# Halved further tiles, regrouped router logits, and layer one's evictions ahead of single weight splits

**Trace summary.** How to read it: one execution, slowest core, us unless ns; L and a number is a source line. 1 busy time by engine, 2 the same in 40 slices (tenths; PEclk the granted TensorE clock), 3 DMA queues, 4 the chain that set the end, 5 groups by cost and what they waited for, 6 DMA issues and landing times.

```text
span 830.6 us, 13938 instructions
## 1 busy us (share of the span) xinstructions
PE 772.3 (93%) x5298; PEld 631.1 (76%) x5298; DVE 496.0 (60%) x860; ACT 408.8 (49%) x675; POOL 247.8 (30%) x237
## 2 busy tenths in 40 slices
PE   7999999999994998999999837999999999999996
PEld 6667666666662986888888627879799897989795
DVE  6988878788877775556666166525164462536121
ACT  5887777788786354444554133324153351525110
POOL 4000000000000434333333004555555483737341
PEclk9999999999998899999999977999999999999999
DMA  5527212320004676677676504626274573445111
GB/s 184 204 77 248 64 47 101 100 84 22 27 27 152 216 244 210 206 235 234 227 232 216 179 1 123 211 91 218 80 241 152 179 241 129 151 148 175 42 40 39
DMA packets 48552, 120.37 MB, mean 145 GB/s; under 512 B 9682, under 2 KB 11752, under 8 KB 48208
## 3 DMA queue, kind: packets, MB, share of 16 engines
q1 hardware_dynamic: 35320, 87.19, 31.3%
q0 software_dynamic: 10496, 25.53, 9.4%
q10 hardware_dynamic: 2648, 6.43, 2.1%
HBM read 104.09 MB, written 16.61 MB: 145 GB/s over the span
## 4 chain that ended last, share of the span: by engine, by line
PE 81%; DVE 7%; ACT 5%; DMA 4%; issue 1%; SPq 0%; POOL 0%; POOLq 0%; DVEq 0%; ACTq 0%
PE ps L1319 25%; PE ps L1300 25%; PE ps L1128 7%; PE ps L1153 7%; PE ps L1137 5%; ACT probs L494 2%; PE ps L1288 2%; PE ps L1347 2%; PE ps L1363 2%; DVE row_low L767 2%; PE ps L1166 2%; DMA raw<-in_moe_w 2%; PE ps L1096 1%; ACT Q L485 1%; PE ps L1104 1%
## 5 line engine op out<-in xcount | busy, mean ns | idle before, releaser
L970 DVE TENSOR_TENSOR w_lo<-raw,w_hi 128x1024 fp32r<-128x1024 f32 x120 | 145.6, 1226 | 42.3 <-ACT w_hi L615 41.4
L615 ACT ACTIVATE w_hi<-raw 128x1024 fp32r<-128x1024 f32 x120 | 125.2, 1056 | 91.0 <-PE ps L1300 58.6
L380 POOL DMA_INDIRECT xm<-x_tokens,ids x40 | 43.0, 1075 | 314.2 <-DVE ids L936 294.9
L1300 PE MATMUL ps<-w_hi,hT_hi 128*128 128x512 f32 (+1 forms) x320 | 128.5, 401 | 2.5 <-DVE hT_lo L981 2.5
L1300 PE MATMUL ps<-w_hi,hT_lo 128*128 128x512 f32 (+1 forms) x320 | 125.5, 392 | 0.0
L1300 PE MATMUL ps<-w_lo,hT_hi 128*128 128x512 f32 (+1 forms) x320 | 125.0, 391 | 0.0
L767 DVE TENSOR_REDUCE row_low<-ps 128x1 f32<-128x768 f32 x96 | 91.4, 953 | 30.9 <-PE ps L1128 30.4
L494 ACT ACTIVATE probs<-ps,exp_in 128x768 f32<-128x768 f32 x96 | 95.2, 992 | 19.8 <-DVE exp_in L771 19.8
L1128 PEld LDWEIGHTS ps<-K,Q 128*128 128x128 f32 (+1 forms) x384 | 65.3, 189 | 43.4 <-issue 31.6
L1319 PE MATMUL ps<-xTm_hi,w_hi 128*128 128x224 f32 (+1 forms) x512 | 94.7, 306 | 1.8 <-ACT xTm_hi L607 1.4
L1128 PE MATMUL ps<-K,Q 128*128 128x512 f32 (+3 forms) x384 | 92.7, 363 | 2.3 <-ACT probs L494 2.2
(11 more groups left out here) (217 smaller groups left out, 1040.0 us busy)
## 6 DMA issues: line engine op xcount, KB each, us to landing
raw<-in_moe_w SPq DMA_DIRECT2D x128, 512.0 KB, 4.5
rows_K<-in_k SPq DMA_DIRECT2D x8, 768.0 KB, 4.3
rows_Q<-in_q SPq DMA_DIRECT2D x8, 768.0 KB, 5.8
v<-in_v SPq DMA_DIRECT2D x8, 384.0 KB, 3.4
out<-zero_row ACTq DMA_DIRECT2D x1, 3072.0 KB, 16.2
x_tokens<-x_sb ACTq DMA_DIRECT2D x2, 1536.0 KB, 5.8
x_sb<-x_tokens SPq DMA_DIRECT2D x12, 256.0 KB, 5.9
xm<-x_tokens,ids POOLq DMA_INDIRECT x40, 3.6
```

What stands on the lines that cost most here:

```text
L380: return g.indirect_dma_start(out=dst, out_offset=None, in_=rows, in_offset=bass.IndirectOffsetOnAxis(ap=idx, axis=0), bounds_check=rows.s ...
L615: a.activation(w_hi[E % 2][:, c, :], raw[:, c % RING, :], ACT.Copy).then_inc(split_hi, 1)
L970: v_.tensor_tensor(w_lo[E % 2][:, c, :], raw[:, c % RING, :], w_hi[E % 2][:, c, :].bitcast(f32), ALU.subtract).then_inc(split_lo, 1)
L1300: last = te.matmul(ps[0:rows, bank, :], x_[:, fc, h * P:h * P + rows], w_[par][:, c, w], start=(fc == 0 and i == 0), stop=(fc == KF - 1 an ...
```

**Timings so far.**

| what | before |
|---|---|
| time, median of 3 runs (lowest to highest) | 832.27 us (830.17 to 832.74) |
| the profiled execution: its own time, its span | 832.36 us, 830.6 us |
| busy: TensorE (PE), VectorE (DVE), ScalarE (ACT), GpSimd (POOL) | 772.3, 496.0, 408.8, 247.8 us |
| PE busy from 340 to 460 us (layer one, from its third expert) | 119.85 of 120 us |
| PE busy from 620 to 700 us (layer two, experts without further tiles) | 80.00 of 80 us |
| PE busy from 460 to 500 us (between the layers) | 23.19 of 40 us, granted clock 0.80 |
| one further tile on the chain of waits: up product (L1347), down product (L1363) | 3.71, 3.70 us |
| one split: ACT w_hi (L615), DVE w_lo (L970), 120 each | 1.056 and 1.226 us |

**Computes.**

```python
def _attn_ref(q, k, v, proj):                     # 2 x 8 heads, 768 x 64
    q_bucket, k_bucket = (sign bits of q @ proj, k @ proj, 6 bits, as a number)
    mask = q_bucket[:, :, :, None] == k_bucket[:, :, None, :]
    scores = np.where(mask, (q @ k.T) / sqrt(D), -1e9)
    attn = softmax(scores)
    return attn @ v

def _moe_ref(x, expert_emb, tau, w1, w2):         # N, D, E, F = 1536, 512, 8, 1024
    logits = normalized(x) @ normalized(expert_emb).T / tau
    expert_idx, gate_w = argmax(logits), its softmax probability
    for e in range(E):
        mask = expert_idx == e
        h = np.maximum(x[mask] @ w1[e], 0.0)
        out[mask] = gate_w[mask, None] * (h @ w2[e])

def _moe2_ref(x, w_gate, w_noise, noise, w1, w2): # the same sizes
    noisy_logits = x @ w_gate + np.log1p(np.exp(x @ w_noise)) * noise
    top2, top2_w = two largest of noisy_logits, their softmax
    for e in range(E):
        for k in range(2):
            mask = top2[:, k] == e
            h = np.maximum(x[mask] @ w1[e], 0.0)
            out[mask] += top2_w[mask, k, None] * (h @ w2[e])

# reference: attention, heads put side by side to 1536 tokens of 512, then _moe_ref, then _moe2_ref; float32
```

**Patch.** Three things change. `rest` works on the hidden units in two halves, with own banks and semaphore counts, and places the transposes of one half between matmuls of the other or of the down product. x2's 12 blocks go through the router in groups of 4, 4, 3 and 1 instead of three groups of 4. In all of layer one, as so far in its first expert only, an eviction is issued before the splits: one split follows each of the four evictions, and the last four follow the evictions of the next expert's transposed rows; before, two splits stood ahead of each eviction. Layer two keeps its order. VectorE's `macro` and `copy_x2` change in the same way as ScalarE's and are left out of the diff; so are the new shape of `hid` and the lines of `rest` that the new ones replace.

```diff
--- before
+++ after
@@ -45,6 +45,7 @@
...
+    GROUPS = ((0, 4), (4, 8), (8, 11), (11, 12))
...
@@ -218,7 +219,7 @@
...
-        H0, HT = 0, 2
+        H_BANKS, HT_BANKS = (0, 1), (2, 0)
...
@@ -620,28 +621,30 @@
...
                     for i in range(KF // FC):
-                        if E:
+                        if L:
                             split(E + 1, *range(FC * i, FC * (i + 1)))
                         n = KF // FC * e + i
                         act.wait_ge(s["up_ps"], n + 1)
                         a.activation(hT_hi[:, FC * i:FC * (i + 1), 0:TW],
                                      ps[:, n % UP_BANKS, 0:FC * TW].rearrange("p (k n) -> p k n", n=TW),
                                      ACT.Relu).then_inc(s["up_hi"], 1)
-                        if not E:
-                            split(1, i)
+                        if not L:
+                            split(E + 1, i)
                     for h in range(MT):
                         if e + 1 < NX:
                             x_macro(e + 1, h)
-                    if not E:
-                        split(1, *range(KF // FC, NCH))
+                    if not L:
+                        split(E + 1, *range(KF // FC, NCH))
...
-                    act.wait_ge(s["h_ps"], r + 1)
-                    a.activation(hid[:], ps[:, H0, 0:F // QR], ACT.Relu).then_inc(s["h_ev"], 1)
-                    act.wait_ge(s["hT_ps"], r + 1)
-                    a.activation(hTr[:], ps[:, HT, 0:F // QR].rearrange("p (c n) -> p c n", n=P), ACT.Copy).then_inc(s["hT_ev"], 1)
+                    halves = KF // QR
+                    for c in range(halves):
+                        act.wait_ge(s["h_ps"], halves * r + c + 1)
+                        a.activation(hid[:, c, :], ps[:, H_BANKS[c], 0:P], ACT.Relu).then_inc(s["h_ev"], 1)
+                        act.wait_ge(s["hT_ps"], halves * r + c + 1)
+                        a.activation(hTr[:, c, :], ps[:, HT_BANKS[c], 0:P], ACT.Copy).then_inc(s["hT_ev"], 1)
...
@@ -656,22 +659,24 @@
...
             def logits_out(gr):
+                t0, t1 = GROUPS[gr]
                 act.wait_ge(lg_ps, gr + 1)
-                a.activation(logT[:, gr * LG * P:(gr + 1) * LG * P], ps[:, LOGIT_T[gr % 2], :], ACT.Copy).then_inc(lg_ev, 1)
+                a.activation(logT[:, t0 * P:t1 * P], ps[:, LOGIT_T[gr % 2], 0:(t1 - t0) * P], ACT.Copy).then_inc(lg_ev, 1)
...
             for t in range(0, NT, 2):
-                if t > LG and t % LG == 2:
+                if t in (6, 10):
                     logits_out(t // LG - 1)
...
-            logits_out(NT // LG - 1)
-            act.wait_ge(logit_ps, NT // LG)
+            logits_out(2)
+            logits_out(3)
+            act.wait_ge(logit_ps, len(GROUPS))
...
@@ -1217,19 +1224,21 @@
             def routing(L):
                 def logits(gr):
 
-                    pe.wait_ge(rx_act, LG // 2 * (gr + 1))
-                    pe.wait_ge(rx_dve, LG // 2 * (gr + 1))
+                    t0, t1 = GROUPS[gr]
+                    W = (t1 - t0) * P
+                    pe.wait_ge(rx_act, (t1 + 1) // 2)
+                    pe.wait_ge(rx_dve, t1 // 2)
                     if gr >= 2:
                         pe.wait_ge(lg_ev, gr - 1)
                     for kk in range(KD):
-                        last = te.matmul(ps[kk * RT:(kk + 1) * RT, LOGIT_T[gr % 2], :], gate_w[:, kk, :],
-                                         x2T[gr % 2][:, kk, :], start=True, stop=True)
+                        last = te.matmul(ps[kk * RT:(kk + 1) * RT, LOGIT_T[gr % 2], 0:W], gate_w[:, kk, :],
+                                         x2T[gr % 2][:, kk, 0:W], start=True, stop=True)
                     last.then_inc(lg_ps, 1)
 
                 def logits_back(gr):
 
                     pe.wait_ge(lg_ev, gr + 1)
-                    for t in range(LG * gr, LG * (gr + 1)):
+                    for t in range(*GROUPS[gr]):
                         last = te.matmul(ps[:, LOGIT, t * 2 * NX:(t + 1) * 2 * NX], logT[:, t * P:(t + 1) * P],
                                          fold[:], start=True, stop=True)
                     last.then_inc(logit_ps, 1)
@@ -1245,12 +1254,14 @@
...
                         last.then_inc(rx_ps, 1)
-                        if t > LG and t % LG == 1:
+                        if t in (5, 9):
                             logits(t // LG - 1)
-                        if t > LG and t % LG == LG - 1:
+                        if t in (7, 11):
                             logits_back(t // LG - 1)
-                    logits(NT // LG - 1)
-                    logits_back(NT // LG - 1)
+                    for gr in (2, 3):
+                        logits(gr)
+                    for gr in (2, 3):
+                        logits_back(gr)
...
@@ -1335,35 +1346,50 @@
...
                 def rest(e, r):
-                    par = e % 2
+                    par, halves = e % 2, KF // QR
+
+                    def up(c, kks):
+                        for kk in kks:
+                            for w_ in (w_hi, w_lo):
+                                for j in range(QR):
+                                    f = (halves * j + c) * P
+                                    last = te.matmul(ps[j * RT:(j + 1) * RT, H_BANKS[c], 0:P], xTr[:, kk, :],
+                                                     w_[par][:, kk, f:f + P].bitcast(f32),
+                                                     start=(kk == 0 and w_ is w_hi), stop=(kk == KD - 1 and w_ is w_lo))
+                        if kks[-1] == KD - 1:
+                            last.then_inc(s["h_ps"], 1)
+
+                    def turn(c):
+                        pe.wait_ge(s["h_ev"], halves * r + c + 1)
+                        te.transpose(ps[:, HT_BANKS[c], 0:P], hid[:, c, :], ident[:]).then_inc(s["hT_ps"], 1)
+
+                    def down_rest(c, js):
+                        W = DM // QR
+                        if js[0] == 0:
+                            pe.wait_ge(s["hT_ev"], halves * r + c + 1)
+                        for j in js:
+                            fc = halves * j + c
+                            chunk, at_col = NC1 + fc // 2, fc % 2 * DM
+                            for w_ in (w_hi, w_lo):
+                                for i in range(QR):
+                                    last = te.matmul(ps[i * RT:(i + 1) * RT, YR, 0:W], hTr[:, c, j * RT:(j + 1) * RT],
+                                                     w_[par][:, chunk, at_col + i * W:at_col + (i + 1) * W].bitcast(f32),
+                                                     start=(c == 0 and j == 0 and w_ is w_hi),
+                                                     stop=(c == halves - 1 and j == QR - 1 and w_ is w_lo))
+                        return last
+
                     pe.wait_ge(s["xr_in"], 16 * (r + e + 1))
                     te.transpose(ps[:, XTR, 0:P], xr[:], ident[:]).then_inc(s["xr_ps"], 1)
                     pe.wait_ge(s["xr_ev"], r + 1)
-
...
-                    last.then_inc(s["h_ps"], 1)
...
+                    up(0, (0, 1, 2, 3))
+                    up(1, (0, 1))
+                    turn(0)
+                    up(1, (2, 3))
                     pe.wait_ge(s["yr_ev"], r + 1)
...
-                    last.then_inc(s["yr_ps"], 1)
+                    down_rest(0, (0, 1))
+                    turn(1)
+                    down_rest(0, (2, 3))
+                    down_rest(1, (0, 1, 2, 3)).then_inc(s["yr_ps"], 1)
...
```

More of the change, by code:

```diff
@@ L161, in attention_moe_kernel @@
         hTr, xTr = sb("hTr", [P, KF // QR, P]), sb("xTr", [P, KD, RT])
-        hid = sb("hid", [P, F // QR])
+        hid = sb("hid", [P, KF // QR, P])
         place[0] = arena + 2 * NCH * CW * 4
@@ L857, in copy_x2 @@
                     dve.wait_ge(rx_ps, t + 1)
-                    if t >= 2 * LG:
-                        dve.wait_ge(lg_ps, t // LG - 1)
-                    v_.tensor_copy(x2T[t // LG % 2][:, :, t % LG * P:(t % LG + 1) * P],
+                    gr = [t0 <= t < t1 for t0, t1 in GROUPS].index(True)
+                    at_col = (t - GROUPS[gr][0]) * P
+                    if gr >= 2:
+                        dve.wait_ge(lg_ps, gr - 1)
+                    v_.tensor_copy(x2T[gr % 2][:, :, at_col:at_col + P],
                                    ps[:, t % X2_BANKS, :].rearrange("p (k n) -> p k n", n=P)).then_inc(rx_dve, 1)
@@ L1341, in rest @@
                     pe.wait_ge(s["xr_ev"], r + 1)
[L1343 to L1349, removed]
-                    last.then_inc(s["h_ps"], 1)
[L1351 to L1355, removed]
-                    pe.wait_ge(s["yr_ev"], r + 1)
[L1357 to L1365, removed]
-                    last.then_inc(s["yr_ps"], 1)
+                    up(0, (0, 1, 2, 3))
+                    up(1, (0, 1))
+                    turn(0)
+                    up(1, (2, 3))
+                    pe.wait_ge(s["yr_ev"], r + 1)
+                    down_rest(0, (0, 1))
+                    turn(1)
+                    down_rest(0, (2, 3))
```

(1 more changed line is left out.)

**Forecast.** TensorE was taken to set the time in both expert layers, so only its few waits and the serial stretch between layers could go. Minus 3.6, 2.5 and 0.5, plus 0.7, sum to minus 5.9 from 832.27: 826.3 us, range 823.8 to 829.8.

**Effect.** Change in run time: +2.3%.

The changed kernel took 851.37 us (median of 4 runs, 848.11 to 853.52) against 832.5 us before: a ratio of 1.0232, 95% interval 1.0212 to 1.0252. It is 19 us slower, where 6 us less was forecast. The profiled execution took 848.11 us with a span of 846.4 us, 15.8 us more than before.

What follows compares the result with a forecast made beforehand.

Steps and rivals of the forecast that it cites:

- doubled records at no cost: Leftover-row tile, layer two: halving the moving width doubles the records, but each product's matmul work stays at 3.7 us.
- The evictions behind matmuls: Leftover-row tile, run four times in layer two: TensorE's waits for hid and hTr (2.0 and 1.9 us) go; minus 3.6 us.
- Layer one's evictions ahead of the splits: Second expert of layer one: the 2.5 us wait for hT_lo goes once the eviction comes first; minus 2.5 us.
- The late output at layer one's end: Eighth expert: the first row block's output waits for late splits, perhaps until 460, and pushes the last scatter; plus 0.7 us.
- The router groups of 4, 4, 3 and 1 blocks: Between the layers: the last logits product, eviction and turn (1.07, 0.60, 1.06 us in series) overlap; minus 0.5 us.
- The rival named for the slower side: Layer one: late splits hold back the weight ring, six experts wait 1.3 us each, some 834 us; chance of slower 0.04.

**Why the prediction was wrong.**

**The main cause.** The change is slower because the two halves double the up product's instructions in the further tile, and TensorE then has to wait for instructions when it jumps over that code. With everything but the halves the kernel took 828.44 us; with them 851.37. The profiled execution had stops of 5.06, 1.99, 1.87 and 2.63 us inside the experts, each 1 to 21 matmuls after a jump over the unused tile and each ended 1.3 to 1.5 us after a 16 KB load of instructions had landed. None of them is left without the halves. That size does it, and not the interleaving, is shown by a kernel with the old order and the up product merely cut into twice as many instructions (840.48 us beside 831.04; in the trace 3.1 of its 9.3 us are another loss, in the second expert), and by one with the halves but the old number of instructions (829.63 us, no stop over 0.7 us in the experts).

The Trainium skill, page "Runtime: NRT & Kernel Launch", section "Instruction fetch mechanics", says that instructions are fetched in order in blocks of 16 KiB (256 instructions), and that a taken branch whose target isn't in the window already fetched "forces a DMA fetch of the target page before execution can continue". The traces agree in the size (68 loads, 1.11 MB) and in what ends a stop. They differ in the place: directly at such a jump TensorE waited 0.64 us at most, and the long stops come 1 to 21 matmuls later, ended by the load after that. By the Trainium skill's 256 instructions a block, as an estimate, the tile's code grew from some 390 instructions (195 matmul records, each with its weight load) to some 520, that is from 1.5 blocks to just over 2. By the same figure of the Trainium skill, again as an estimate, the matmul and weight-load records that ran make 41 blocks before and 43 after, and 60 and 68 with the tile's code in the 12 experts that jump over it: nearly the 61 and 68 loads seen. Where the limit lies between 390 and 520 instructions was not tried. At layer one's end a jump over the short tile, too, gave a stop of 2.5 us (without the halves), where it cost nothing.

**The failed step: doubled records at no cost.** The prediction saw that the up product in halves of 128 columns has twice the records, and priced that only where the tile is executed, at 3.7 us for either width. That holds: with the code doubled and the old order an executed tile's up product took 3.75 us, 3.71 before. But the tile runs four times, and 12 experts jump over it. Those jumps were in no term of the sum. They are what made the kernel 19 us slower: in the changed kernel's trace the "issue" time (TensorE idle, waiting for no data that the profile shows) before the experts' up products came to 14.7 us, 0.3 before, and the clock fell to 0.50 behind the longest stop.

**The evictions behind matmuls, minus 3.6.** Right in mechanism and nearly in size. The waits of 2.0 and 1.9 us for the tile's two evictions vanished, and an expert with a tile took 43.1 instead of 43.9 us where no stop fell in it: 0.8 us a tile, 3.2 over four.

**Layer one's evictions ahead of the splits, minus 2.5.** Right while the tile's code is short: without the halves the second expert took 23.28 us instead of 25.92. With the halves the same order costs time. The last four splits free the weight ring at the end of an expert, so DMA traffic, mostly weights, runs at some 330 GB/s while TensorE stands in the fifth expert's stop; with the old order put back there were 70 GB/s, that stop fell from 5.06 to 3.44 us, the eighth expert's from 1.99 to 0.67, and the kernel took 843.64 us. That the order lengthens the stops is shown; that it does so through the traffic is inferred. Traffic alone makes no stop: without the halves 289 GB/s ran around the same jump, and TensorE did not stand still there.

**The late output at layer one's end, plus 0.7.** The first block's output did come later (without the halves it began 2.1 us ahead of layer one's last matmul's end, before 5.5 us), but it did not push the last scatter, which was issued 1.6 us behind that end in both. No loss shows: without the halves TensorE needed 48.4 us from layer one's last matmul to layer two's first up product, before 49.7.

**The router groups of 4, 4, 3 and 1 blocks, minus 0.5.** The last logits stretch fell from 2.84 to 2.53 us, a gain of 0.3. The 8 additional matmul records also moved the code of layer two: with the halves alone two experts there lost 0.08 and 1.68 us in breaks after 14 and 13 matmuls, with the router groups too, layer one's order still the old one, they lost 2.08 and 2.93 us after 6 and 5.

**The rival named for the slower side** was the weight ring held back by the late splits. It did not happen: without the halves, experts 3 to 7 took 22.6 to 22.8 us, before 22.6 to 22.9.

So the sum of what the change was meant for was sound: without the halves the kernel gained 2.6 us (828.44 beside 831.04), where the three terms that do not concern the tile (2.5 and 0.5 to gain, 0.7 to lose) add up to 2.3. That they agree so well is partly luck: the loss of 0.7 did not come, and the gain of 0.5 was 0.3. What was missing is the cost that lies outside the executed instructions. How the 19 us split exactly can't be said, since the three parts work on the same stops: halves alone cost 6 us, halves and router groups 13, all three 19.

**What to carry to other kernels.**

Code under a run-time condition can cost something when it is not run, too: count the instructions that a jump passes over, not only those that are executed, and keep such a body short, even where cutting its matmuls finer is free for the engine (3.75 and 3.71 us here). In a trace, "issue" time (idle, with no data waited for) on a busy engine a few instructions behind a jump, ended by a load in the instruction queue, is the sign; try first whether the stops go away with fewer instructions for the same work. And a change elsewhere, here another order of splits (5.06 instead of 3.44 us) or 8 more matmul records ahead (2.08 instead of 0.08 us), can make such a stop longer.

**What the runs showed of the hardware.**

- In all the traces compared here, each idle gap of TensorE over 1 us that "issue" explains behind a jump or behind layer one's end finished 1.3 to 1.6 us after a 16 KB instruction load had ended.
- Skipped code seems to be loaded all the same: the tile's 64 additional matmul records run in 4 of 16 experts, so that 5% more matmuls ran, yet the instruction queue (queue 8) made 11% more loads, 68 instead of 61, and 61 again in both kernels with the short tile.
- The place of the code counts: a stop 14 matmuls behind the jump lasted 0.08 us, one 6 matmuls behind it 2.08 us, in the same expert, after 8 more matmul records ahead of layer two.
- The two instruction loads around a jump began 4.2 and 3.3 us apart with no weights under way (160 and 84 GB/s of other traffic, fifth and eighth expert) and 5.7 and 5.5 us apart beside weight loads (284 and 280 GB/s in all).
- A stop of 5.06 us brought the granted clock from 1.00 (367.0 to 370.7 us) to 0.50; the next 20 matmuls of 224 columns took 4.0 us at that level. After a stop of 1.68 us (fifteenth expert, halves alone) it was still 1.00.
